# Moving the low-part subtractions of the second layer's weights from VectorE to GpSimd

## The diff under test

The 12 pieces on VectorE become four whole subtractions on GpSimd, one for each 128-row part of the layer's first weights (2304 elements per partition) and one for the output weights (1920), each behind ScalarE's high part of it; the two waits of TensorE count 3 and 4 of them. The split of layer 2's first tile moves on VectorE from behind project step 9 to behind project step 8.

```diff
-W2_LOW_AT = {5: (0,), 6: (1, 2), 7: (3, 4), 8: (5, 6), 9: (7, 8), 10: (9, 10), 11: (11,)}
...
             def project2(b, b2, f):
                 if f == 0:
-                    pe.wait_ge(w2_split, 12)
+                    pe.wait_ge(w2_split, 4)
...
-            pe.wait_ge(w2_split, 9)
+            pe.wait_ge(w2_split, 3)
...
-            def low_w2(n):
-
-                a, third = divmod(n, 3)
-                dve.wait_ge(w2_high, a + 1)
-                if a < 3:
-                    f = slice(third * FF2, (third + 1) * FF2)
-                    dve.tensor_tensor(w2l[:, a, f], w2raw[:, a, f], w2h[:, a, f].bitcast(F32), ALU.subtract
-                                      ).then_inc(w2_split, 1)
-                else:
-                    f = slice(third * J2 // 3, (third + 1) * J2 // 3)
-                    dve.tensor_tensor(wo_l[:, f, :], wo_raw[:, f, :], wo_h[:, f, :].bitcast(F32), ALU.subtract
-                                      ).then_inc(w2_split, 1)
-
             for s in PLAN_MOE:
                 layer1(s, NBLK - 1)
-                if s[0] == "project" and s[1] in W2_LOW_AT:
-                    for n in W2_LOW_AT[s[1]]:
-                        low_w2(n)
-                if s == ("project", J1 // 2 + 1):
+                if s == ("project", J1 // 2):
                     split(0, 0, 0)
...
                 for s in PLAN_ATT:
                     attention(s, i + 1)
 
+            for a in range(3):
+                pool.wait_ge(w2_high, a + 1)
+                pool.tensor_tensor(w2l[:, a, :], w2raw[:, a, :], w2h[:, a, :].bitcast(F32), ALU.subtract
+                                   ).then_inc(w2_split, 1)
+            pool.wait_ge(w2_high, 4)
+            pool.tensor_tensor(wo_l[:, :, :], wo_raw[:, :, :], wo_h[:, :, :].bitcast(F32), ALU.subtract
+                               ).then_inc(w2_split, 1)
```

## What the kernel has to compute

```python
def _moe_ref(x, w_in, w_out, alpha):          # x 3072 x 320, w_in 320 x 2048
    h = x @ w_in
    g = np.maximum(h, 0.0) + alpha * np.minimum(h, 0.0)
    return g @ w_out

def _moe2_ref(x, w1, w2, w3, w_out):          # w1, w2, w3 320 x 768
    h = np.maximum(np.maximum(x @ w1, x @ w2), x @ w3)
    return h @ w_out
```

## Baseline

| | |
|---|---|
| median of 3 runs | 796.36 us (794.91 to 798.22) |
| profiled execution, its own time | 796.36 us |
| span of the profile | 794.5 us, mean granted clock 0.985 |
| PE busy | 751.2 us (95%) |
| DVE busy | 534.7 us (67%) |
| ACT busy | 298.5 us (38%) |
| POOL busy | 185.9 us (23%) |
| chain that ended last | PE 69%, DVE 19%, issue 5%, DMA 4% |

### Profiler output for the unedited kernel

The page is one execution under the profiler, slowest core; times in us unless marked ns, Lnnn a source line. Parts: engine busy times, 40 slices in busy tenths (PEclk is TensorE's granted clock), DMA queues, the critical chain, the costliest instruction groups (busy, mean ns, idle before and its releaser), DMA issues.

```text
span 794.5 us, 13951 instructions
## 1 busy us (share of the span) xinstructions
PE 751.2 (95%) x4658; PEld 700.2 (88%) x4658; DVE 534.7 (67%) x882; ACT 298.5 (38%) x685; POOL 185.9 (23%) x202
## 2 busy tenths in 40 slices
PE   1559999999999999999999999999999999999997
PEld 1549999999999999999999999898888888888886
DVE  7597997997997997997997995844242332434222
ACT  3534435535535525525526534631111212121211
POOL 5392342342342342342442410000000000000000
PEclk9968999999999999999999999999999999999999
DMA  6980321321321321321320007220010202000000
GB/s 198 273 249 10 104 94 36 107 86 37 107 84 37 113 78 39 114 75 40 116 72 25 0 0 225 68 79 27 32 42 1 73 0 73 0 34 1 33 1 33
DMA packets 37144, 55.92 MB, mean 70 GB/s; under 512 B 3329, under 2 KB 27458, under 8 KB 36738
## 3 DMA queue, kind: packets, MB, share of 16 engines
q1 hardware_dynamic: 36690, 54.57, 21.5%
q10 hardware_dynamic: 432, 1.06, 0.5%
HBM read 47.65 MB, written 7.96 MB: 70 GB/s over the span
## 4 chain that ended last, share of the span: by engine, by line
PE 69%; DVE 19%; issue 5%; DMA 4%; SPq 1%; ACT 1%; DVEq 0%; ACTq 0%; POOL 0%
PE bank L641 25%; PE bank L598 15%; DVE scale L937 4%; PE bank L614 4%; PE bank L534 3%; PE bank L616 3%; PE bank L615 3%; PE bank L654 3%; PE bank L656 3%; PE bank L655 3%; DMA wout_raw<-in_w_out 2%; DVE g_full L966 2%; DVE g_lo L954 2%; PE bank L619 2%; PE bank L618 2%
## 5 line engine op out<-in xcount | busy, mean ns | idle before, releaser
L598 PE MATMUL bank<-x_split,w_hi 128*128 128x384 f32 x640 | 183.0, 351 | 0.7 <-ACT x_split L739 0.7
L598 PE MATMUL bank<-x_split,w_lo 128*128 128x384 f32 x384 | 130.8, 341 | 0.0
L598 PEld LDWEIGHTS bank<-x_split,w_hi 128*128 128x128 f32 x640 | 119.1, 191 | 2.8 <-DVE g_full L966 1.8
L774 ACT ACTIVATE g_hi<-g_full 128x384 fp32r<-128x384 f32 x128 | 66.6, 520 | 125.4 <-DVE g_full L966 125.4
L954 DVE TENSOR_TENSOR g_lo<-g_full,g_hi 128x384 fp32r<-128x384 f32 x128 | 89.4, 698 | 21.3 <-ACT g_hi L774 20.4
L758 ACT ACTIVATE g_full<-bank 128x384 f32<-128x384 f32 x128 | 62.4, 487 | 98.2 <-PE bank L598 97.9
L1003 DVE TENSOR_TENSOR best<-bank,first_of_max 128x512 f32<-128x512 f32 x36 | 24.9, 691 | 108.2 <-PE bank L641 81.3
L614 PE MATMUL bank<-g_hi,wproj 128*128 128x384 f32 x256 | 93.9, 367 | 2.4 <-DVE g_lo L954 1.8
L966 DVE SCALAR_TENSOR_TENSOR g_full<-g_full,beta,bank 128x384 f32<-128x384 f32 x128 | 77.7, 607 | 16.2 <-ACT g_full L758 16.2
L616 PE MATMUL bank<-g_hi,wproj 128*128 128x384 f32 x256 | 86.6, 338 | 0.0
L615 PE MATMUL bank<-g_lo,wproj 128*128 128x384 f32 x256 | 86.4, 337 | 0.0
(11 more groups left out here) (115 smaller groups left out, 1487.8 us busy)
## 6 DMA issues: line engine op xcount, KB each, us to landing
u_bcast<-u_scratch SPq DMA_DIRECT2D x24, 512.0 KB, 4.3
kvo<-in_kvo SPq DMA_DIRECT2D x24, 484.0 KB, 3.4
out<-final SPq DMA_DIRECT2D x6, 640.0 KB, 3.5
layer_scratch<-rows SPq DMA_DIRECT2D x8, 384.0 KB, 2.4
q_t<-in_q_t SPq DMA_DIRECT2D x24, 120.0 KB
k_t<-in_k_t SPq DMA_DIRECT2D x48, 60.0 KB
wproj_raw<-in_w_out SPq DMA_DIRECT2D x1, 2560.0 KB, 17.7
w_raw<-in_w_max SPq DMA_DIRECT2D x2, 1152.0 KB, 9.2
```

Of the source, the lines that this page charges most:

```text
L598: ins = pe.matmul(ps[:, 0:T], w[:, a, f], xs[:, x, :], start=(m == 0), stop=(m == 7))
L774: act.activation(gh[:, j % G_SLOTS, :], gf[:, j % GF_SLOTS, :], ACT.Copy).then_inc(g_hi_done, 1)
```

## On the chip

Change in run time: +0.95%.

| | before | after |
|---|---|---|
| median | 797.29 us (4 runs, 794.91 to 799.09) | 804.48 us (4 runs, 802.93 to 806.68) |
| span of the profile | 794.5 us | 803.0 us |
| PE busy | 751.2 us | 754.5 us |
| DVE busy | 534.7 us | 541.9 us |
| ACT busy | 298.5 us | 298.8 us |

The ratio is 1.0095, 95% interval 1.0068 to 1.0121: 5.4 to 9.6 us slower, with 806.5 us forecast in a range of 803 to 810. The change is under 1%, but the whole interval lies above 1. VectorE lost 12 instructions and is busy 7.2 us longer; that is the first sign in the page.

The account below looks back on a forecast made before the run. TensorE was taken to bound layer 1's tail; g_lo blocked behind four GpSimd instructions (+10.7), the split (+1.2) and a removed wait (-1.75) net +10 us. Forecast 806.5 us, 80% range 803 to 810.

Parts of the forecast that it names:

- The blocking, read from rows of another stage: VectorE beside GpSimd: an all-SBUF operation waits for the whole GpSimd instruction, and one passes per gap; read from operations of 1.74 and 2.27 us.
- Which operations are blocked: VectorE: every operation with all operands in SBUF, the 0.56 us g_lo subtraction included; g_lo of steps 6 to 9 pass.
- The size: Tail of layer 1: +10.7 for step 9's g_lo, +1.2 for the split, -1.75 for a removed wait; net +10 us.
- the fourth blocked step: Step 9 of layer 1: its g_lo is done at 519.4, where TensorE started that step at 508.68; +10.7 us.
- the split close behind it: VectorE's x2 split comes right behind step 9's g_lo with less slack; +1.2 us.
- a wait of the kernel before that goes: TensorE's wait for g_lo ahead of 516.21, caused by two w2_low pieces and the x2 split on VectorE; -1.75 us.
- The way to the other side: VectorE only slowed, its slack covers that, only the removed 1.75 us wait shows: 794.6 us; faster 0.04, same 0.05.

## Looking back

### Why the prediction was right

**Main cause.** The kernel went from 797.29 to 804.48 us because each of the four long GpSimd subtractions (5.1 to 5.5 us for 2304 elements per partition, 4.6 us for 1920) shuts out one VectorE subtraction of two SBUF operands until it ends. That subtraction makes `g_lo`, the low part of a hidden activation, which TensorE needs once per step of 2.81 us. It took 0.56 us before and 5.18, 4.30, 4.28 and 3.47 us after. Without the four instructions (low weight parts left out) the kernel took 794.44 us. With the same elements in twelve short instructions that also pause for the split of layer 2's first tile it took 793.99 us, and with the pause but four long instructions 804.05 us.

**The blocking, read from rows of another stage: right.** The forecast rested on two VectorE operations on eight elements of an early stage, which took 1.74 and 2.27 us beside GpSimd's subtractions and ended when one of them ended (the shortest of the same operations in that trace took 0.17 us each). The runs show it for `g_lo` at every length of the GpSimd instruction: a GpSimd instruction of 14.81 us made a `g_lo` of 14.86 us; pieces of about 2.1 us made `g_lo` of 1.0 to 1.9 us; `g_full`, with one operand in PSUM, stayed at 0.60 us. The Trainium skill, "SBUF — State Buffer", section "Who interferes with whom", states that a VectorE instruction with two SBUF inputs contends with a GpSimd instruction that reads SBUF, because its second input comes through the read interface that they share, and that the shared pair is locked for a whole instruction. The traces agree: 14.86 us against 0.56 us, and nothing on the PSUM form.

**Which operations are blocked: right for `g_lo`, too wide as a rule.** The forecast let four `g_lo` through, one per GpSimd instruction, and that is what the trace has. It named as blocked every VectorE operation with all operands in SBUF, and the trace of the kernel before already has one that is not: a reciprocal, with one SBUF input and an SBUF output, lies wholly inside a GpSimd subtraction (46.00 to 47.14 in 44.97 to 47.58), and all 48 of them took 1.14 to 1.16 us.

```profile
44.97 2.61 POOL L1146 TENSOR_TENSOR w_lo<-w_raw,w_hi 128x1024 fp32r<-128x1024 f32 x1
...
46.00 1.14 DVE L937 RECIPROCAL scale<-scale 128x160 f32<-128x160 f32 x1
```

The sum did not need the rule to be that wide, since `g_lo` has two SBUF inputs. The forecast did not ask what happens when VectorE comes to the split while GpSimd works. In the changed kernel the split starts behind GpSimd's end (518.32 against 517.45) and is clean; with twelve pieces and no pause the split took 7.06 us and TensorE waited 5.48 us, so cutting the instructions alone gave 802.83 us.

**The size: about 1 us too much in the trace.** The forecast sum was +10 us: 10.7 us later at the fourth blocked step, 1.2 us for the split close behind it, and 1.75 us back for a wait of the kernel before that goes. The stage from the first blocked `g_lo` to layer 2 grew by 9.0 us. Counted from its start, the fourth blocked project step came 9.7 us later, the next one, behind the split, another 1.1 us, and the one after that got 1.8 us back. So the term that was too large is the first. It held about 1.2 us for the gaps and the last `g_lo`, but GpSimd ran its four instructions in 20.5 us with hardly a gap, and the last `g_lo` ended 0.43 us behind them, 20.9 us after GpSimd's start where 22.0 were forecast. The medians moved by 7.2 us (5.4 to 9.6 by the interval). Why that is less than the 9.0 us of the stage is not shown; the kernel before itself had medians of 797.29, 796.25 and 795.27 us in three sets of runs.

**The way to the other side: it did not happen, and now it is clear what it needs.** "VectorE only slowed, within its slack" came about only with short instructions and the pause: 793.99 us, ratio to the kernel before 0.9985 (0.9969 to 1.0001). Whether that is a gain at all the interval leaves open.

**A second effect, which stayed off the path in the changed kernel.** Behind the first wait of 2.61 us TensorE was granted about half its clock, and matmuls started 0.32 us apart instead of 0.175. Windows of the changed kernel (start and end, length, busy time and instructions of PE, PEld, DVE, ACT and POOL, granted clock, DMA share, GB/s):

```profile
499.90:502.50 2.60, 0.02 (x1) 0.00 (x0) 2.60 (x2) 0.00 (x0) 2.60 (x2) 1.00 0.78 248
502.50:505.90 3.40, 3.37 (x11) 3.37 (x12) 2.81 (x2) 2.87 (x3) 3.40 (x1) 0.51 0.03 11
```

That is the lower of the two levels, 1.2 GHz. The ten intervals from 502.53 to 505.89 took 3.36 us instead of 1.75. It cost nothing at the end, since the next `g_lo` was ready only at 507.89, and TensorE's wait for it shrank to 0.79 us. That accounts for 1.6 us of the 2.5 us by which TensorE's waits (8.1 us) fall short of the 10.6 us that the four instructions cost. The other 0.9 us lie around the waits, where the first matmul behind each starts some 0.15 us later than the listed wait and the second 0.1 us later again.

It does not always stay off the path. With twelve short instructions and no pause TensorE waited 5.48 us at the split, the granted clock behind it was 0.50, and the next project step began 2.1 us later than at the usual 2.81 us, though its `g_lo` had long been ready. So of the 8.35 us between the stage of that run (36.06 us) and the one with the pause (27.71 us), 2.1 us are the clock and most of the rest is the wait.

### What to carry to other kernels

An idle GpSimd is no free place for elementwise work while VectorE has instructions with two SBUF inputs on the critical path: read which VectorE rows change their duration where GpSimd runs. Here those with a PSUM input did not, the reciprocal with one SBUF input did not, and the cast from SBUF to SBUF did. What counts is the length of one GpSimd instruction against the slack of the VectorE instruction that it can meet, not GpSimd's total work. Cutting the instructions shorter than that slack was not enough here, where VectorE has several such operations in a row (the split, 2.9 us alone and 7.06 us beside the pieces): GpSimd also had to stand still meanwhile, and a wait of one line did that. Still shorter pieces without the wait were not tried.

### What the runs showed of the hardware that was not expected

- A wait for GpSimd stands inside the duration of the VectorE row, with no idle time and no releaser: `g_lo` rows of 5.18 and 14.86 us. The table of waits put it down to VectorE (`g_lo`), never to GpSimd.
- The cast of the split reads one SBUF operand and also waited beside GpSimd: 2.09 us against 0.95. The reciprocal reads one too and did not wait.
- Cutting is not free on GpSimd: its work took 20.5 us in four instructions and 24.8 us in twelve without the pause (23.5 us with it). Whether that is a cost of each instruction or time in which VectorE held it up is not shown.
- The first idle stretch of TensorE (2.61 us) was followed by the lower clock; later ones of 2.41 and 1.45 us in the same trace were not. With four long instructions and the pause, a wait of 2.41 us (up to 524.13) was followed by it: the granted clock was 0.71 in the mean over 524.1 to 526.5 us. So the length of the last wait alone does not tell whether the clock falls.
